# Clustered attention: the masks of a pair of heads and the fourth head's splitting one step later, values weighed five steps behind their scores

**Profile.** The page is one execution under the profiler, slowest core; times in us unless marked ns, Lnnn a source line. Parts: engine busy times, 40 slices in busy tenths (PEclk is TensorE's granted clock), DMA queues, the critical chain, the costliest instruction groups (busy, mean ns, idle before and its releaser), DMA issues.

```text
span 798.4 us, 12360 instructions
## 1 busy us (share of the span) xinstructions
PE 764.2 (96%) x4290; PEld 714.2 (89%) x4290; DVE 429.7 (54%) x704; ACT 334.9 (42%) x679; POOL 188.6 (24%) x210
## 2 busy tenths in 40 slices
PE   5999999899899988989999999999999999999998
PEld 4888898798898987889999999999999999999997
DVE  5224988898788887552212115367434444434442
ACT  5124987788788787442212114343121111112111
POOL 2120576867757765410000000000000000000000
PEclk9999999999999999999999999999999999999999
DMA  9734464645645322330000003232000001001001
GB/s 282 161 100 101 109 145 110 134 115 126 133 109 132 90 66 53 100 105 1 1 1 1 0 0 93 90 109 80 1 19 22 1 0 40 0 0 39 1 1 39
DMA packets 63572, 54.07 MB, mean 68 GB/s; under 512 B 31264, under 2 KB 51760, under 8 KB 63536
## 3 DMA queue, kind: packets, MB, share of 16 engines
q1 hardware_dynamic: 63536, 53.59, 26.1%
HBM read 31.50 MB, written 3.19 MB: 43 GB/s over the span
## 4 chain that ended last, share of the span: by engine, by line
PE 70%; POOL 15%; issue 6%; DMA 2%; ACT 2%; DVE 2%; SPq 1%; POOLq 1%; ACTq 0%; DVEq 0%
PE slot L572 55%; PE acc L572 12%; POOL xf L519 3%; POOL xf L515 3%; PE slot L635 2%; POOL xl L525 2%; POOL v L468 1%; DMA xo<-xf 1%; POOL oh L494 1%; POOL v L464 1%; DMA early<-in_moe_w_out 1%; DVE w L1183 1%; POOL c L486 1%; PE slot L686 1%; POOL c L487 1%
## 5 line engine op out<-in xcount | busy, mean ns | idle before, releaser
L572 PE MATMUL slot<-xh,w 128*128 128x384 f32 (+1 forms) x1024 | 276.9, 336 | 0.0
L572 PEld LDWEIGHTS slot<-xh,w 128*128 128x128 f32 x1024 | 186.9, 188 | 2.4
L572 PE MATMUL slot<-xl,w 128*128 (+1 forms) x512 | 172.3, 336 | 0.0
L1020 ACT CAST gh<-gf 128x384 fp32r<-128x384 f32 x64 | 32.9, 514 | 204.2 <-PE acc L572 178.2
L1126 DVE TENSOR_TENSOR pl<-slot,ph 128x384 fp32r<-128x384 f32 x192 | 97.5, 549 | 13.9 <-ACT ph L895 12.6
L1120 DVE TENSOR_REDUCE nm<-slot 128x1 f32<-128x768 f32 x96 | 91.3, 951 | 22.3 <-PE slot L572 21.7
L572 PEld LDWEIGHTS slot<-xl,w 128*128 128x128 f32 x512 | 96.0, 188 | 2.3
L635 PE MATMUL slot<-ident,pf 128*128 128x128 f32 x576 | 82.5, 277 | 14.0 <-DVE pl L1126 13.8
L895 ACT CAST ph<-slot 128x384 fp32r<-128x384 f32 x192 | 83.4, 485 | 28.0 <-PE slot L635 27.1
L887 ACT ACTIVATE pf<-slot,nm 128x768 f32<-128x768 f32 x96 | 87.8, 915 | 15.3 <-DVE nm L1120 15.2
L635 PEld LDWEIGHTS slot<-ident,pf 128*128 128x128 f32 x576 | 67.6, 141 | 24.8 <-DVE pl L1126 19.1
(11 more groups left out here) (121 smaller groups left out, 1115.3 us busy)
## 6 DMA issues: line engine op xcount, KB each, us to landing
stage<-in_moe_w SPq DMA_DIRECT2D x16, 256.0 KB, 3.3
stage<-in_moe_w_in SPq DMA_DIRECT2D x16, 256.0 KB, 2.7
stage<-in_moe_w_out SPq DMA_DIRECT2D x16, 256.0 KB, 3.0
qk<-in_q SPq DMA_DIRECT2D x16, 192.0 KB, 3.7
qk<-in_k SPq DMA_DIRECT2D x16, 192.0 KB, 4.2
vn<-in_v SPq DMA_DIRECT2D x16, 192.0 KB, 3.3
stage<-in_moe_w SPq DMA_DIRECT2D x6, 512.0 KB, 5.3
q<-k SPq DMA_DIRECT2D x16, 192.0 KB, 2.7
```

The source lines that it names most:

```text
L572: return nc.tensor.matmul(o, a, b, start=start, stop=stop)
L1020: copy(gh[j % 2][:, :], gf[j % 2][:, :]).then_inc(gh_done, 1)
```

**Starting point.**

- time, median of 3 runs: 801.8 us (800.17 to 802.02)
- the profiled execution: 800.21 us, its span 798.4 us
- TensorE busy: 764.2 us (96%), 4290 matmuls and transposes
- VectorE busy: 429.7 us (54%)
- ScalarE busy: 334.9 us (42%)
- GpSimd busy: 188.6 us (24%)
- granted TensorE clock: 0.996
- stretch 80 to 240 us (attention), busy of 160 us: TensorE 151.5, VectorE 141.1, ScalarE 131.4, GpSimd 109.5

**Computes.**

```python
B, H, S, D = q.shape                                   # 2, 8, 768, 64; 16 centroids a head
q_assign = np.argmax(np.einsum('bhsd,hcd->bhsc', q_n, c_n), axis=-1)
k_assign = np.argmax(np.einsum('bhsd,hcd->bhsc', k_n, c_n), axis=-1)
mask = q_assign[:, :, :, None] == k_assign[:, :, None, :]
scores = np.where(mask, scale * np.matmul(q, k.transpose(0, 1, 3, 2)), -1000000000.0)
attn = np.exp(scores - np.max(scores, axis=-1, keepdims=True))
attn = attn / (np.sum(attn, axis=-1, keepdims=True) + 1e-09)
x = np.matmul(attn, v)                                 # then turned to tokens x 512
x = ((x @ w1) * (x @ w2) @ w3) @ moe_w_out             # 512 -> 1024 -> 1024 -> 512
h = x @ w_in                                           # 512 -> 2048
out = (np.maximum(h, 0) + alpha * np.minimum(h, 0)) @ w_out
```

**Modification.** The third pick, with the DMA of the masks, goes from m = 8 to m = 9. The values are weighed with the probabilities of tile c-5 instead of c-6, and the sums are drained one step sooner; the steps at which a finished head is added, normalised and split keep their places (`LX` is 6, as `LW` was). Only the fourth head of a turn, which was split one step sooner than the other three, is now split at the same step as they. For that a turn's loop starts at step 11 instead of 10. The turn before the last is written out behind the loop on four engines, so that it doesn't prepare a head that isn't there.

```diff
-LT, LW = 4, 6
-LEAD = 2 * T6 - 2
+LT, LW, LX = 4, 5, 6
+LEAD = 2 * T6 - 1
...
-def prepared(c, last):
+def prepared(it, c, last):
...
-            4: [("pick1", j + 2, 0)], 6: [("pick2", j + 2, 0)], 8: [("pick3", j + 2, 0)],
+            4: [("pick1", j + 2, 0)], 6: [("pick2", j + 2, 0)], 9: [("pick3", j + 2, 0)],
             10: [("turned", j + 4, 0)], 11: [("turned", j + 4, 1)]}.get(m, [])
-    return [(kind, head, half) for kind, head, half in plan if not last or head < HB]
+    there = HB if last else 2 * HB if isinstance(it, int) and it == TURNS - 2 else 3 * HB
+    return [(kind, head, half) for kind, head, half in plan if head < there]
...
 def finished(c):
-    j, u = divmod(c - T6 - LW, T6)
+    j, u = divmod(c - T6 - LX, T6)
     return (j, u) if 0 <= j < HB else (None, None)
...
 def split_now(c):
     j, u = finished(c)
-    return j if j is not None and u == (4 if j < HB - 1 else 3) else None
+    return j if u == 4 else None
...
# on GpSimd, TensorE, ScalarE and VectorE alike:
-            with pool.Fori(0, TURNS - 1) as it:
+            with pool.Fori(0, TURNS - 2) as it:
                 for c in steps():
                     step(it, c, False)
+            for c in steps():
+                step(TURNS - 2, c, False)
...
# ScalarE and VectorE, in the last turn:
                 if c in (28, 30):
-                    act.wait_ge(pv_done, tile(TURNS - 1, c - LW))
+                    act.wait_ge(pv_done, tile(TURNS - 1, c - LX))
                     ab_hi(0, c // 2 - 14, True)
```

More of the change, by code:

```diff
@@ L345, in step @@
                     next_qk(it, c // 12 * 2 + 4 + c % 12 // 7)
-                for kind, j, half in prepared(c, last):
+                for kind, j, half in prepared(it, c, last):
                     if kind == "turned" and half == 1:
@@ L532, in step @@
                 out_head, u = finished(c)
-                for kind, h, _ in prepared(c, last):
+                for kind, h, _ in prepared(it, c, last):
                     if kind in ("pick1", "pick2"):
@@ L738, in _ @@
                     product_wc(c // 2, range(4 * (c % 2), 4 * (c % 2) + 4))
-            with pe.Fori(0, TURNS - 1) as it:
+            with pe.Fori(0, TURNS - 2) as it:
                 for c in steps():
                     step(it, c, False)
+            for c in steps():
+                step(TURNS - 2, c, False)
             xhv, xlv = xview(xh), xview(xl)
@@ L945, in _ @@
                     wc_copy(NF - 2 + c // 2, c // 2)
-            with act.Fori(0, TURNS - 1) as it:
+            with act.Fori(0, TURNS - 2) as it:
                 for c in steps():
                     step(it, c, False)
+            for c in steps():
+                step(TURNS - 2, c, False)
             def w12_hi(f):
@@ L1176, in _ @@
                 step(0, c, False)
-            with dve.Fori(0, TURNS - 1) as it:
+            with dve.Fori(0, TURNS - 2) as it:
                 for c in steps():
                     step(it, c, False)
+            for c in steps():
+                step(TURNS - 2, c, False)
             def w12_lo(f):
@@ L1219, in _ @@
                 if c in (28, 30):
-                    dve.wait_ge(pv_done, tile(TURNS - 1, c - LW))
+                    dve.wait_ge(pv_done, tile(TURNS - 1, c - LX))
                     ab_lo(0, c // 2 - 14)
```

**After the run.** The kernel now needs 1.0% less time.

The changed kernel takes 792.67 us (median of 4 runs, 791.99 to 793.16) against 800.98 us before (4 runs, 798.71 to 802.02): ratio 0.9896, 95% interval 0.9871 to 0.9921, so 8.3 us or 1.0% faster. The span of the profiled execution goes from 798.4 to 790.2 us. The sum of the prediction was 9.4 us; its parts came out otherwise.

What follows compares the result with a forecast made beforehand. TensorE was taken to bound the attention, held up by the loop through ScalarE and VectorE. The terms 4.5 + 5.4 - 0.5 gave 9.4 us off 801.8; forecast 792.5 us, range 789.5 to 797.5.

Steps and rivals of the forecast that it cites:

- moving the masks: VectorE's 5.2 us wait in six visits for GpSimd's one-hot masks goes to zero; 4.5 us counted as gain.
- splitting the fourth head later: ScalarE's wait to split the fourth head, once a turn, goes: 1.8 us a stall, 5.4 us in three turns.
- the weighing: Weighing values at five steps adds no wait, since the transposing ahead already needs the same remainder; no gain counted.
- waits that come back: The masks' gain brings ScalarE forward against GpSimd, so some 0.5 us may return as a new wait.
- writing the turn out: The written-out turn should cost nothing.
- The danger that was priced: Masks' DMA lands 2 us late at seven pairs: 14 us lost against 9.4 gained, 806 us; chance of slower 0.06.

Runs made afterwards that it cites:

- the fastest kernel: Changed kernel with weighing at six steps, row sums added before the second pick, ScalarE's last-head split behind the feed-forward's fourth weight row: 786.09 us, ratio 0.9817.

**Why the prediction was right in the time and wrong in its parts.**

**The outcome.** 8.3 us were gained (800.98 to 792.67), 9.4 were forecast, at 792.5: 4.5 from moving the masks, 5.4 from splitting the fourth head later, nothing from the weighing, less 0.5 for waits that come back. The main cause is the fourth head's later split: with it alone, and the loop moved and one turn written out as it needs, the kernel took 794.01 us against 800.76, 6.8 us of the gain; writing the turn out alone changed nothing (ratio 1.0006).

**The fourth head: right.** The prediction took the stall of 1.8 us from the distance of two mask turnings with it (32.5 us) and without (30.7 us), times three turns: 5.4 us. After the change the long kind is gone: pairs take 30.85 us, towards the end 30.6. The 6.8 us measured with this part alone have an interval of some 2.6 us to either side, and 5.4 is inside it. What the sum left out is the clock: once in the profiled execution before, the stall was followed by 3.6 us at a granted clock of 0.53, that is at the lower of TensorE's two levels, 1.2 instead of 2.4 GHz, which cost another 1.4 us. The Trainium skill (TensorE: Matmul & The Clock Gate, Part 1) has the same two levels, full rate when TensorE was busy and half rate when it was not. The trace agrees on the levels; that a fall follows an idle time it bears out only in part, since the same stall a turn earlier had none.

**The masks: wrong, the step being "a step later GpSimd is done, so this goes to zero", worth 4.5 us.** The masks' wait did go to zero, the time did not follow. With the masks alone a step later the kernel took 803.15 us against 800.76. The prediction looked at the one instruction that waited and not at the next one of the same step that depends on the same engine: the reciprocal of the row sums waited 8.9 us for GpSimd in place of the masks' 5.2. When that was relieved too, by adding to the sums earlier, ScalarE's wait for the normalising grew within the attention from 6.7 to 12.9 us, and the time fell by 0.7 us, no more than can be told; the profiled executions show some 2.7 us, so the chain gave back a part. What binds is GpSimd's in-order chain, 15.6 us from the first pick to the values' split. In the changed kernel one operation of 1.01 us more inside it cost 6.4 us over the kernel (0.86 us a pair), one of 0.83 us just ahead of it 0.8 us, which can't be told from nothing, and left the pair at 30.85 us. That the same chain took the masks' gain in the kernel before is read from the waits and not tested by itself. The prediction had allowed 0.5 us to come back as a wait of ScalarE; all of the 4.5 came back, first on VectorE. And it had left out how little room there was: TensorE was busy for 29.3 of the 30.68 us of a pair.

**Weighing at five: wrong, the step being "adds no wait".** It looked only at the remainder of the probabilities and not at the other operand, which GpSimd splits late, nor at the accumulator, which ScalarE has yet to drain: 4.0 and 2.4 us of new waits in the changed kernel, 2.9 us more without a releaser, and pairs of 30.85 us against 30.6 with six steps. It also drained the last head a step sooner, which the prediction had not counted, so that a wait of 2.67 us behind the attention fell away. The two about cancel: alone it gave a ratio of 1.0000 (0.9978 to 1.0022).

**Why the total fitted.** An expected 4.5 us from the masks did not come. In the two profiled executions, 8.2 us apart, the gain was made of the fourth head's three stalls (5.4 us), one slow stretch behind them (1.4), the wait that fell away behind the attention (2.7) and 1.1 us that the changed kernel was ahead when the attention began, less some 2.6 us that the new waits cost in the attention. Only the first was in the forecast. That the total was hit is luck. Whether the masks a step later help within the changed kernel stays open: with them a step earlier again it took 793.73 us, 1.4 us more by the ratio, within the intervals, while the attention itself was 0.7 us shorter.

**The danger that was priced,** masks that land too late for the pair's first score, did not show: no wait of the scores for a DMA stands among TensorE's waits.

**What to carry to other kernels.**

When a wait for an in-order engine is relieved, look for the next instruction that waits for the same engine; if its work stands back to back, much of what one station gains is lost at the next. What did count here was moving a consumer further back, behind the chain's end; taking work out of the chain was not tried. A small extra operation inside the chain and one just outside it tell in two kernels whether an engine binds that is busy for 24% of the span (though for 22.2 of the 30.68 us of a pair in the attention). Read too how much idle time the bottleneck has left in the stretch, as no relieved wait can bring more. And before a product is moved ahead, list all that it waits for: both operands and the accumulator; if the move pays only at a border of two stages, mend that border: with the weighing left where it was, the row sums added to earlier and the last head's split moved behind other work the kernel took 786.09 us, and 792.3 us without that last move.

**What the runs showed of the hardware.**

Runs of one kernel differ by some 8 us (10 with the masks a step later and the sums early), and over half of that goes with TensorE's clock. The 64 runs of the kernel before that were taken beside the experiments had spans of 795.6 to 803.3 us; the five at the highest mean granted clock, 0.998, took 795.6 to 798.1, the four at 0.989 took 800.3 to 803.1. Within the runs of each kernel the span grew by some 5.5 us for each 0.01 of mean clock, in the kernel before alone by 5.9. This is a correlation; no run sets the clock. One stretch of 3.6 us at 0.53 is 0.002 of the mean (3.6 x 0.47 / 798) and so some 1.2 us by that rate. Read directly it cost 1.4 us in a pair, and behind the attention 1.6 us, where a block of matmuls that took 6.25 us at full clock took 7.9.

Such stretches did not follow every idle time. In the profile before, none came after 1.56 us at 156.8 us, and one came after 1.58 us at 219.9 us. Behind the attention the clock fell after idle times of 2.40 us (changed kernel) and 2.67 us (kernel before). With weighing at six and the sums early TensorE idled 3.13 us at that place and the mean clock of the execution was 1.000.

The six runs of the fastest kernel had a mean clock of 0.999, the kernel before on the same chip 0.995; by that rate some 2 us of its 14 us are fewer slow stretches.

Executions also differ before the attention is under way: the first reciprocal of the row sums came at 90.05 us in the kernel before and at 88.11 with only a turn written out, a change that acts only later.
